# First four up products on unsplit fp32 operands, with unread products ahead of them

### What does this kernel compute?

```python
# attention: B=4, H=8, S=768, D=48
for t in range(S):
    cur = einsum('bhd,bhe->bhde', u[None] * k[t], v[t])
    y[t] = einsum('bhd,bhde->bhe', r[t], state + cur)
    state = w[t][..., None] * state + einsum('bhd,bhe->bhde', k[t], v[t])
x = y.reshape(3072, 384)
# MLP: d_model 384, d_ff 2048
h = x @ w_in
x = (h * cos(h)) @ w_out
# soft mixture: 8 experts, 4 slots each; softmax of x @ phi over tokens and over slots,
# slot inputs -> relu(in @ w1) @ w2 -> combined per token
```

### Which lines change?

The first four up slots of the first tile multiply win_raw by x_raw directly, in fp32: three matmuls for nine. The low part of the first stage of w_in, still wanted by later tiles, is made in slot 14. The split of x moves behind the first gate, and other splits of weights move to other slots. On VectorE, the two splits ahead of x are gone, and the second tile's first quad makes its scans and reading there; its steps are listed one slot earlier. Loads of w_in and w_out are separated, and w_out's later stages are loaded later. Fourteen matmuls whose result nobody reads (128 by 384) stand in TensorE's first-tile program: two and four around the last attention products, eight behind them.

```diff
-SECOND_SLOTS = [[-2, -2, -1, -1, 0, 1, 2, 3, 4, 5, 6, 6, 7], [2, 5, 3, 4, 7, 8, 9, 10, 10, 11, 12, 12, 13]]
+SECOND_SLOTS = [[-3, -3, -2, -2, -1, 0, 1, 2, 3, 4, 5, 5, 6], [3, 4, 4, 5, 6, 7, 8, 10, 10, 11, 12, 12, 13]]
-ACT_PARTS = {1: [4], 3: [5], 5: [6], 7: [7]}
-DVE_FIRST, DVE_PARTS = [0, 1], {0: [2], 1: [3], 6: [4], 7: [6], 8: [5], 13: [7]}
+ACT_PARTS = {1: [3], 3: [4], 5: [5], 7: [6], 9: [7]}
+RAW_UP = NF // NSTAGE
+DVE_PARTS = {1: [1], 2: [2], 6: [3], 7: [4], 8: [5], 11: [6], 13: [7], 14: [0]}
...
-            load_weights(0)
-            load_weights(1)
+            load_win(0)
+            load_wout(0)
+            load_win(1)
             load_quad(1, 0)
             move_first_y(0)
             move_first_y(1)
             load_products(1, 0)
             load_tokens(1, 0)
-            load_weights(2)
+            load_wout(1)
+            load_win(2)
             load_quad(1, 1)
             load_tokens(1, 1)
-            load_weights(3)
+            load_wout(2)
+            load_win(3)
+            load_wout(3)
...
                 high_of_weights(2)
-                high_of_weights(3)
                 first_y(1)
...
             first_tile()
-            x_out(0, X_OUT_SLOT)
             for slot in range(FIRST_SLOT, 0):
                 for T, q, step in quads_at(0, slot):
                     attention(T, q, step)
+            x_out(0, X_OUT_SLOT)
...
+                if q:
+                    unread(2)
                 general_sums(0, q, FIRST_BANKS[q])
...
                 first_y(0)
+                pe.wait_ge(w_hi, 2)
+                unread(4)
                 first_y(1)
+                unread(8)
+
+            def unread(times):
+                for _n in range(times):
+                    t.matmul(ab[0][:, 0:DM], win[:, 0, HI, 0, :], wout[:, 0, HI, :], start=True, stop=True)
...
+            def raw_up(f):
+                if f == 0:
+                    pe.wait_ge(w_in[0], 16 * (NF // NSTAGE))
+                    for q in range(QUADS):
+                        pe.wait_ge(x_in[q], XQ)
+                wait(pe, g_done, 0, NF, f - 1)
+                for k in range(DK):
+                    last = t.matmul(hb[f % 2][:, 0:TT], win_raw[:, f, LO, k, :], x_raw[:, k, :], start=(k == 0), stop=(k == DK - 1))
+                last.then_inc(h_full, 1)
...
-                for n in DVE_FIRST:
-                    low_of_weights(n)
...
                 decays(1, 0)
-                scale(1, 0, seed)
-                x_low(0, X_OUT_SLOT)
                 products_of_last(dve, 1, 0)
                 wait(dve, kr_in[0], 0, 32, 32)
                 v.tensor_tensor(k_end[:, :], kT[0][:, :], zs[0][:, :], ALU.mult).then_inc(k_end_done, 1)
+                scale(1, 0, seed)
                 prefix(1, 0, seed)
+                reading(1, 0)
...
+                        if slot == 0:
+                            x_low(0, X_OUT_SLOT)
```

More of the change, by code:

```diff
@@ L64 @@
 QUAD_STEPS = 13
-SECOND_SLOTS = [[-2, -2, -1, -1, 0, 1, 2, 3, 4, 5, 6, 6, 7], [2, 5, 3, 4, 7, 8, 9, 10, 10, 11, 12, 12, 13]]
+SECOND_SLOTS = [[-3, -3, -2, -2, -1, 0, 1, 2, 3, 4, 5, 5, 6], [3, 4, 4, 5, 6, 7, 8, 10, 10, 11, 12, 12, 13]]
 NSTAGE = 4
 WEIGHT_ORDER = [n + half * NSTAGE for n in range(NSTAGE) for half in range(2)]
-ACT_PARTS = {1: [4], 3: [5], 5: [6], 7: [7]}
-DVE_FIRST, DVE_PARTS = [0, 1], {0: [2], 1: [3], 6: [4], 7: [6], 8: [5], 13: [7]}
+ACT_PARTS = {1: [3], 3: [4], 5: [5], 7: [6], 9: [7]}
+RAW_UP = NF // NSTAGE
+DVE_PARTS = {1: [1], 2: [2], 6: [3], 7: [4], 8: [5], 11: [6], 13: [7], 14: [0]}
 FOLD_SLOT = 12
-LOW_BY_DVE = DVE_FIRST + [n for slot in sorted(DVE_PARTS) for n in DVE_PARTS[slot]]
+LOW_BY_DVE = [n for slot in sorted(DVE_PARTS) for n in DVE_PARTS[slot]]
 USES = ["kt0", "kt1", "a01h0", "a01h1", "a2h0", "a2h1", "yp0", "yp1"]
@@ L536, in load_first_tokens, with load_win @@
                 sp.dma_start(FIRST_KTOK[q][:, :, :, :], ktok_d[0, q]).then_inc(first_rk_in[q], 16)
-            def load_weights(stage):
+            def load_win(stage):
                 n = NF // NSTAGE
@@ L542, in load_weights, with load_wout @@
                                  win_d[:, f * P:(f + 1) * P].rearrange("(k p) n -> p k n", p=P)).then_inc(w_in[stage], 16)
+            def load_wout(stage):
+                n = NF // NSTAGE
                 fs = slice(stage * n, (stage + 1) * n)
@@ L1093, in mlp @@
                     f = slot
-                    if f == 0:
+                    if T == 0 and f < RAW_UP:
+                        raw_up(f)
+                        return
+                    if f == (0 if T else RAW_UP):
                         wait(pe, x_lo_done, T, DK, 1)
@@ L1099, in mlp @@
                         low_part(2 * f // (NF // NSTAGE))
+                    if T == 1 and f == 0:
+                        low_part(0)
                     wait(pe, g_done, T, NF, f - 1)
@@ L1103, in mlp @@
                     for k in range(DK):
-                        if f == 0 and k:
+                        if f == (0 if T else RAW_UP) and k:
                             wait(pe, x_lo_done, T, DK, k + 1)
@@ L1589, in low_of_weights @@
                 dve.wait_ge(w_hi, n + 1)
+                if n == 0:
+                    dve.wait_ge(h_full, RAW_UP)
                 v.tensor_tensor(weights_part(i, LO), weights_part(i, LO, True),
```

### Where does the old version spend its time?

One profiled execution on the slowest core, in us unless ns is written; L12 is line 12 of the kernel. 1 busy time (PEld: TensorE's weight loads), 2 busy tenths in 40 slices (PEclk: granted clock), 3 DMA queues, 4 the chain that ended last, 5 costly groups with the idle time before them and its releaser, 6 DMA issues.

```text
span 616.0 us, 12255 instructions
## 1 busy us (share of the span) xinstructions
PE 570.7 (93%) x4610; PEld 518.3 (84%) x4610; DVE 430.2 (70%) x865; ACT 370.3 (60%) x813; POOL 210.8 (34%) x192
## 2 busy tenths in 40 slices
PE   3758898999999999999999999999999999997984
PEld 3647787999999999999899989999999999986362
DVE  7978798987778768877797869786887443444132
ACT  4645646575757576756666675748575867664021
POOL 3403353444333434433434342524334223222000
PEclk9979899999999999999999999999999999999897
DMA  8967234132313223231414141413100039968438
GB/s 321 332 204 241 82 104 126 59 117 65 104 46 118 73 70 95 68 115 39 143 40 142 40 142 40 142 39 126 57 15 7 4 126 401 397 234 295 128 111 276
DMA packets 47459, 81.35 MB, mean 132 GB/s; under 512 B 4256, under 2 KB 29984, under 8 KB 47392
## 3 DMA queue, kind: packets, MB, share of 16 engines
q1 hardware_dynamic: 47392, 80.48, 39.7%
HBM read 71.02 MB, written 4.72 MB: 123 GB/s over the span
## 4 chain that ended last, share of the span: by engine, by line
PE 80%; DVE 11%; ACT 4%; issue 2%; DMA 1%; SPq 1%; DVEq 0%; ACTq 0%
PE hb L1107 30%; PE yb L1122 29%; PE ab L986 3%; PE ab L974 3%; PE hb L1270 2%; PE ab L968 1%; PE ab L998 1%; PE yb L1242 1%; PE ab L943 1%; PE pb L1132 1%; DVE zs L1346 1%; DVE A L1406 1%; PE pb L1141 1%; PE pb L1153 1%; PE hb L1242 1%
## 5 line engine op out<-in xcount | busy, mean ns | idle before, releaser
L683 POOL TENSOR_TENSOR g_lo<-ang,g_hi 128x384 fp32r<-128x384 f32 x128 | 133.6, 1044 | 303.6 <-ACT g_hi L811 303.6
L1107 PE MATMUL hb<-x_hi,win 128*128 128x384 f32 x768 | 222.9, 345 | 13.7 <-DVE ang L1656 7.7
L1122 PE MATMUL yb<-wout,g_hi 128*128 128x384 f32 x768 | 196.6, 337 | 0.0
L1107 PEld LDWEIGHTS hb<-x_hi,win 128*128 128x128 f32 x768 | 142.1, 190 | 23.3 <-issue 8.6
L1122 PEld LDWEIGHTS yb<-wout,g_hi 128*128 128x128 f32 x768 | 139.0, 189 | 0.4 <-POOL g_lo L683 0.2
L1107 PE MATMUL hb<-x_lo,win 128*128 128x384 f32 x384 | 129.1, 336 | 0.0
L1122 PE MATMUL yb<-wout,g_lo 128*128 128x384 f32 x384 | 129.1, 336 | 0.0
L806 ACT ACTIVATE ang<-hb 128x384 int32<-128x384 f32 x128 | 62.4, 487 | 102.2 <-PE hb L1107 102.1
L1648 DVE SCALAR_TENSOR_TENSOR ang<-ang,hb 128x384 f32<-128x384 int32 x128 | 70.5, 551 | 66.5 <-ACT ang L806 65.7
L1656 DVE SCALAR_TENSOR_TENSOR ang<-ang,hb 128x384 f32<-128x384 f32 x128 | 70.0, 547 | 63.3 <-ACT ang L819 62.8
L817 ACT ACTIVATE ang<-ang 128x384 f32<-128x384 f32 x128 | 67.2, 525 | 50.4 <-DVE ang L1648 50.2
(11 more groups left out here) (244 smaller groups left out, 671.5 us busy)
## 6 DMA issues: line engine op xcount, KB each, us to landing
over_att<-w_dram SPq DMA_DIRECT2D x8, 1536.0 KB, 12.8
zs<-zs_dram SPq DMA_DIRECT2D x16, 384.0 KB, 3.4
zp<-zp_dram SPq DMA_DIRECT2D x16, 384.0 KB, 4.0
kT<-k_by_channel_dram SPq DMA_DIRECT2D x16, 384.0 KB, 5.0
rT<-r_by_channel_dram SPq DMA_DIRECT2D x16, 384.0 KB, 6.4
over_win<-w_dram SPq DMA_DIRECT2D x4, 1536.0 KB, 13.3
over_wout<-w_dram SPq DMA_DIRECT2D x4, 1536.0 KB, 7.8
v_tok<-v_by_token_dram SPq DMA_DIRECT2D x16, 288.0 KB, 3.2
```

The lines of the kernel that those rows point to most:

```text
L683: g.tensor_tensor(g_lo[(T * NF + f) % RING][:, :], ang[f % 2][:, :], g_hi[(T * NF + f) % RING][:, :].bitcast(F32), ALU.subtract).then_inc( ...
L1107: last = t.matmul(hb[f % 2][:, 0:TT], win[:, f, w, k, :], x[:, k, :], start=(n == 0), stop=(n == 3 * DK - 1))
L1122: last = t.matmul(yb[c][:, 0:DM], gx[(T * NF + f) % RING][:, c * P:(c + 1) * P], wout[:, f, w, :], start=(f == 0 and n == 0), stop=(f == N ...
```

### How long did it take before?

| what | value |
|---|---|
| median of three runs | 618.71 us (616.61 to 618.94) |
| profiled execution, its own time | 617.73 us |
| span of its trace | 616.0 us |
| TensorE (PE) busy | 570.7 us, 93% |
| VectorE (DVE) busy | 430.2 us, 70% |
| ScalarE (ACT) busy | 370.3 us, 60% |
| PE share of the chain that ended last | 80% |
| granted TensorE clock, whole span | 0.978 |

### What was predicted before the run?

TensorE bounds the kernel from about 100 us; ahead of that, the late first tile, then VectorE's gates. Savings of 1.2 + 1.3 + about 1.5, near 4 us, gave 614.7 us, range 610.5 to 618.0.

### Faster or slower?

Change in run time: +1.6%.

The changed kernel takes 628.15 us (median of four runs, 626.17 to 628.42) against 618.24 us: 1.0162 times the time before, 95% interval 1.0138 to 1.0187. It is slower by some 10 us. The profiled span is 626.6 us, 10.6 us more than before.

A forecast was written before the change was run, and what follows sets the result against it.

The forecast's parts named there:

- about an even trade: VectorE: splits of 1.76 and 1.75 us leave before x; they and x's difference return in later slots, about equal.
- The counter-case: Strongest way to lose: 5 us of VectorE work packed into slots 0 to 2 holds up gates 0 to 2; 621 us.
- The head start: First tile's start: cast and difference gone, 1.2 us; three fp32 products in 1.9 us instead of 3.26, another 1.3 us.
- loading one stage of w_out later brings x in earlier: Loads ahead of x in the first tile: one w_out stage fewer may bring x in by up to 1 us.
- the unread products earn the full clock: TensorE while x travels: unread products keep it at work, so three fp32 products run at full clock, about 1.9 us.
- The price of an fp32 product: First up slots on TensorE: 384 columns cost 0.64 us, estimated from the tail's 192-column fp32 products starting every 0.16 us.
- The last 1.5 us, idle and low-clock time saved behind the start: Behind the first tile's start: some idle and low-clock time saved, about 1.5 us of the summed gain.

### Why was the prediction wrong?

**The main cause.** The change moved VectorE's making of the low parts of three weight stages to the slot just before TensorE needs them. The up product that opens such a stage (for w_out, the down product) then has to wait for a step of VectorE's program that stands behind the gate that it would otherwise overtake; a gate is the work of ScalarE and VectorE on one up product. Making only those three splits late, in the kernel as it was before, took 627.51 us against 617.96; the whole change took 628.15 us. Making them early again, with all the rest of the change kept, took 619.29 us.

**How a split without slack costs 6 us when it lasts 1.75.** The up product of slot 12 needs the gate of slot 10, and so runs ahead of gate 11. With the split in VectorE's slot 11 it needs gate 11 too, since VectorE works in order and the split stands behind that gate. TensorE stood still from 96.86 to 103.80 us; before, it had waited 1.39 us at this place. When it came back, the granted clock was 0.50, so nine products took 3.25 us where they took 1.64 us before. VectorE then had to wait 3.86 us for the product that it had held up itself. Between ScalarE's reading of the up products of slots 11 and 13 the changed kernel lost 6.20 us; from slot 7 to 8, where another split moved by a single slot and a split of w_out stood ahead of it, 5.94 us. The Trainium skill, in "Trainium Architecture — The Big Picture" (Inside one NeuronCore), says that each engine has an instruction stream of its own and that semaphores alone tie them; the trace fits, with 0.05 us between the split's end and the product that waited for it.

**The step that failed: "about an even trade".** The forecast summed VectorE's work that left the start of the tile and that came back in later slots, and found the sums alike. They are: VectorE is busy 430.2 us before and 430.7 after. But a sum of busy time has no deadlines. The split of w_in's last stage had 13.7 us in hand before and 0.05 us after, that of its third stage 2.5 us and 0.06, that of w_out's second stage 23.1 us and 0.04. All three could be read ahead of the run, from the ends of the splits and the starts of their first users, with the new slot numbers beside them: the third stage's 2.5 us is less than the one slot that it moved by (4.2 us between ScalarE's readings of up products 7 and 8 before).

**The counter-case looked at the wrong slots.** The forecast's way to lose was an overload of VectorE in slots 0 to 2, for 621 us. The mechanism, a split holding up an up product, was the right one, and there was such a wait at the fifth up product: 2.35 us, for which the profile names no releaser, but the product began at 57.09 us, 0.10 us after the end of the split that it needs. But at slot 7 the changed kernel was still 1.25 us ahead; the loss lay in slots 7 and 11, which the forecast did not look at.

**The head start: its price was nearly right, its clock was not to be counted on.** Expected were 2.5 us from the first up slot alone: no cast and difference (1.2), and three fp32 products at full clock in 1.9 us for 3.26. The cast and difference did go. The three fp32 products took 4.19 us at a granted clock of 0.50, so ScalarE read the first up product only 0.63 us earlier than before (41.52 for 42.15 us). In the run with only the last stage's split moved, the same products took 2.19 us at 1.00 and the lead was 3.70 us; in the run with all three splits early, 3.29 us at 0.64 and 1.93 us. These are single executions, and x itself arrives at different times in them: it landed at 37.63 us in the kernel before, and at 36.67 us in that kernel with the splits late, where nothing ahead of x was changed. So up to 1 us of any such lead need not come from the change, nor is it shown that loading one stage of w_out later brings x in earlier, as the forecast allowed for (37.17 us in the changed kernel). That the unread products earn the full clock is not shown either: the first slot had all three of these clocks with them, and 0.57 in the one trace without them, where the kernel took 628.24 us. Nor did the lead decide: with 3.70 us of it, and two of the splits still late, the kernel took 621.52 us.

**The price of an fp32 product was nearly right.** Estimated at 0.64 us for 384 columns, twice the tail's 192-column spacing of two records. Two slots back to back, six products, took 4.15 us, 0.69 us each, at a granted clock of 0.99. The Trainium skill, "FP8 and Floating Point Precision" (TensorE Precision Notes), states four passes for true fp32; the trace agrees: nine split products take 1.56 us in a busy stretch, 0.17 us each, a fourth.

**The last 1.5 us, idle and low-clock time saved behind the start, did not come.** With the splits early again the kernel was at 1.0017 times the time before (1.0000 to 1.0035), no gain. Its lead was 1.93 us at the first up product and 0.78 at the twelfth. The thirteenth then waited 4.3 us for the gate of slot 10: VectorE's last step of that gate started only 0.92 us earlier than before (93.39 for 94.31), and the nine products behind the wait took 1.58 us more than before (3.22 for 1.64) at the low clock, which is more than that. By the next tile's first product the kernel was 1.12 us behind, of which 0.7 is a wait for the split of x. Which of the change's other moves (the second tile's attention steps, the split of x, the split made in slot 14) holds VectorE back there was not separated, and that a better place for the splits would keep the lead was not tried.

### What carries over to other kernels?

When work of an off-path engine is moved to later slots, list for each piece when it ends and when its first user starts, and compare that slack with the move; a sum of busy time that comes out even says nothing. A piece placed in the slot just before its use costs the lead of one engine over the other and, here, the clock behind the pause as well: 6 us for 1.75 us of work. Saving at the start of a pipelined stage is worth what is left of it where the bottleneck engine becomes solid: leads of 1.93 us and 3.70 us at the first product were gone by then.

### What did the hardware show that was not expected?

- A pause cost more than its own length. Behind waits of 6.94 and 4.3 us nine products took 3.25 and 3.22 us at a granted clock of 0.50, for 1.79 us at 1.00: some 1.5 us on top of each. The Trainium skill, "TensorE: Matmul & The Clock Gate" (Part 1: The HAM clock gate), has two levels of clock, set by how busy TensorE has been; these rows show the two levels, 0.50 and 1.00.
- The same program, with eight unread products that end about 3.5 us before the first fp32 product and six transposes between, met that product at either level: 0.50 in the changed kernel's trace, behind 2.34 us without work, and 1.00 in the run with one split moved, behind 2.00 us. A forecast that counts on the clock behind such a pause needs both prices, 4.19 and 2.19 us.
- The same split of 128 by 1,536 elements took 1.73 to 1.76 us at most places and 2.08 to 2.83 us at others, in both kernels. In the six traces each of the longer ones began while an operation of GpSimd was under way (the one of 2.81 us in slot 6 began at 73.41 us, GpSimd's ran from 73.19 to 74.60), and none of the shorter ones began with more than 0.15 us of such an operation still to run. That GpSimd is the reason is not shown by a run of its own.
